# Attention's arena laid out anew, soft units 6 to 8 asked for in its last blocks, the result's zero rows written behind the first gathers

### What does this kernel compute?

```python
# 1 attention, n_global = 8 columns seen by all, n_local = 96 columns back
scores = q @ k.T / sqrt(64) - slope[h] * dist        # where is_global or is_local, else -1e9
x = softmax(scores) @ v                              # -> x [1536, 512]
# 2 soft mixture of experts, 4 slots an expert
logits = x @ phi                                     # [1536, 32]
slot_input = softmax(logits, axis=0).T @ x
slot_out[e] = relu(slot_input[e] @ w1[e]) @ w2[e]    # w1, w2: 8 x (512 x 1024), float32
x = softmax(logits, axis=1) @ slot_out
# 3 top-2 mixture of experts with noisy gates
noisy = x @ w_gate + log1p(exp(x @ w_noise)) * noise
for e in range(8):
    out[rows of e] += gate * (relu(x[rows of e] @ w1[e]) @ w2[e])
```

### What does the change do?

Attention's buffers are ordered so that those free early lie low in the arena: the raw q and k, the biases of heads 0 to 5, then q, k and v of the even pairs. The biases of heads 6 and 7 lie further up. The six early units are loaded after pairs -1 to 4 without the pair left out before. Unit 6 is asked for once all q and k are transposed, unit 7 once the logits of the last pair but one are there, unit 8 in two halves, behind the heads of the last pair but one and behind all heads. The zero rows, 3 MB in two writes during attention before, are one write, issued when the fourth gather of the top-2 layer has arrived, ahead of the load of unit 22 (`up3`), which no longer waits for `c4_ready`.

```diff
+    EARLY_HALF = 5
...
-        v_own[0], v_win[0], qT[0], kT[0] = view(2, QB, HD), view(2, QB - 2, HD), view(S), view(QB, WIN)
-        bias8 = view(H, BCOLS)
-        assert GENERAL_AT <= top[0] - 2 * BCOLS
+        bias_low = view(H - 2, BCOLS)
+        qT[0], kT[0], v_own[0], v_win[0] = view(S), view(QB, WIN), view(2, QB, HD), view(2, QB - 2, HD)
+        assert top[0] >= EARLY_HALF * UNIT // 2
+        general_from = top[0]
         prob = [view(2, WIN) for _ in range(4)]
         probT = [view(2, 2, P) for _ in range(2)]
-        v_win[1], v_own[1], qT[1], kT[1] = view(2, QB - 2, HD), view(2, QB, HD), view(S), view(QB, WIN)
+        v_win[1] = view(2, QB - 2, HD)
+        bias_high = view(2, BCOLS)
+        general_end = X_AT - QB * WIN - S - 2 * QB * HD
+        top[0] = general_end
+        v_own[1], qT[1], kT[1] = view(2, QB, HD), view(S), view(QB, WIN)
+        def bias_of(h):
+            return bias_low[:, h, :] if h < H - 2 else bias_high[:, h - H + 2, :]
...
-            return 2 if n > 2 * E + RING2 else 1
+            return 2 if n > 2 * E + RING2 or n == EARLY + 2 else 1
...
-        ZERO_AFTER = (PAIRS - 1, NPAIR - 4)
...
                 for h in range(halves(n)):
-                    if h:
+                    if h and n == EARLY + 2:
+                        sp.wait_ge(heads_ready, UPB * B)
+                    elif h:
                         sp.wait_ge(unit_loaded[slot_of(n)], loaded(n) - 16)
...
-            UNIT_AFTER = [p for p in range(-1, NPAIR - 2) if p != PAIRS - 1]
+            UNIT_AFTER = range(-1, EARLY - 1)
...
-                if p in ZERO_AFTER:
-                    sp.wait_ge(zeros_made, 1)
-                    part = ZERO_AFTER.index(p)
-                    first, end = [TT * n // len(ZERO_AFTER) for n in (part, part + 1)]
-                    sp.dma_start(out.rearrange("(n p) d -> p n d", p=P)[:, first:end, :],
-                                 zero_row[:].unsqueeze(1).to_broadcast([P, end - first, DM])).then_inc(rows_zeroed, 16)
...
-            sp.wait_ge(heads_ready, UPB * B - QB)
             sp.wait_ge(qk_transposed, 3 * NPAIR)
...
+                if n == EARLY + 1:
+                    sp.wait_ge(logits_ready, 2 * (UPB * B - QB))
                 if n == EARLY + 2:
-                    sp.wait_ge(heads_ready, UPB * B)
+                    sp.wait_ge(heads_ready, UPB * B - QB)
                 if n == EARLY + DURING:
                     sp.wait_ge(part_ready, 1)
                 if n == up3:
-                    sp.wait_ge(c4_ready, 1)
+                    sp.wait_ge(first_arrived[FIRST - 1], 16)
+                    sp.wait_ge(zeros_made, 1)
+                    sp.dma_start(out[0:N].rearrange("(n p) d -> p n d", p=P),
+                                 zero_row[:].unsqueeze(1).to_broadcast([P, TT, DM])).then_inc(rows_zeroed, 16)
...
             pool.wait_ge(tables_ready, 1)
-            pool.wait_ge(rows_zeroed, 16 * len(ZERO_AFTER))
+            pool.wait_ge(rows_zeroed, 16)
...
-                                in1=bias8[:, 2 * pp + h, n0:n0 + nb], scale=-SCALE, scalar=3.0e38,
+                                in1=bias_of(2 * pp + h)[:, n0:n0 + nb], scale=-SCALE, scalar=3.0e38,
```

More of the change, by code:

```diff
@@ L148, in attention_two_moe_layers @@
         v_own, v_win, qT, kT = [[None, None] for _ in range(4)]
-        v_own[0], v_win[0], qT[0], kT[0] = view(2, QB, HD), view(2, QB - 2, HD), view(S), view(QB, WIN)
-        bias8 = view(H, BCOLS)
-        assert GENERAL_AT <= top[0] - 2 * BCOLS
+        bias_low = view(H - 2, BCOLS)
+        qT[0], kT[0], v_own[0], v_win[0] = view(S), view(QB, WIN), view(2, QB, HD), view(2, QB - 2, HD)
+        assert top[0] >= EARLY_HALF * UNIT // 2
+        general_from = top[0]
         prob = [view(2, WIN) for _ in range(4)]
         probT = [view(2, 2, P) for _ in range(2)]
-        general_end = top[0]
-        v_win[1], v_own[1], qT[1], kT[1] = view(2, QB - 2, HD), view(2, QB, HD), view(S), view(QB, WIN)
+        v_win[1] = view(2, QB - 2, HD)
[5 more added lines that the diff above has]
+            return bias_low[:, h, :] if h < H - 2 else bias_high[:, h - H + 2, :]
         assert B > 1
@@ L160, in attention_two_moe_layers @@
         rel, col, penalty = [view(BCOLS) for _ in range(3)]
-        top[0], limit[0] = GENERAL_AT, general_end
+        top[0], limit[0] = general_from, general_end
         rel_all = view(S)
@@ L170, in attention_two_moe_layers @@
         probT_all = view(QB, P)
-        q_block = view(P)
+        q_block = sb("q_block", [P, P])[:, :]
         tmp_all, far_all, bias_all = logit_all, prob_all, loc_all
@@ L479, in _ @@
             load_v(1)
-            UNIT_AFTER = [p for p in range(-1, NPAIR - 2) if p != PAIRS - 1]
-            assert len(UNIT_AFTER) == EARLY
+            UNIT_AFTER = range(-1, EARLY - 1)
             for p in range(-1, NPAIR - 2):
@@ L944, in make_bias @@
             def make_bias(h):
-                vec.scalar_tensor_tensor(bias8[:, h, :], rel, -SLOPES[h] / SCALE, penalty, ALU.mult, ALU.add).then_inc(bias_made, 1)
+                vec.scalar_tensor_tensor(bias_of(h), rel, -SLOPES[h] / SCALE, penalty, ALU.mult, ALU.add).then_inc(bias_made, 1)
             def store_counts():
@@ L1016, in _ @@
                             assert own_steps[0] == ROUND, own_steps
+                vec.memset(credit[:, 2:3], 0.0).then_inc(logits_ready, 2 * (UPB * B - QB))
             with vec.Else():
```

### What does the profiler show before the change?

The page is one execution under the profiler, slowest core; times in us unless marked ns, Lnnn a source line. Parts: engine busy times, 40 slices in busy tenths (PEclk is TensorE's granted clock), DMA queues, the critical chain, the costliest instruction groups (busy, mean ns, idle before and its releaser), DMA issues.

```text
span 389.6 us, 8682 instructions
## 1 busy us (share of the span) xinstructions
PE 363.4 (93%) x2904; PEld 253.3 (65%) x2904; DVE 192.7 (49%) x639; ACT 170.8 (44%) x429; POOL 214.3 (55%) x422
## 2 busy tenths in 40 slices
PE   7799999999997999789799999999999999999990
PEld 6466666666564443446577877777777777777870
DVE  2699988988854010186272453523525426254210
ACT  2666777777531110151372544524525336253310
POOL 3568766667811040012356764777777576766741
PEclk9799999999999999989899999999999999999996
DMA  8987999989799999999676898776868762332542
GB/s 160 237 244 237 221 268 291 284 272 345 278 402 344 400 398 387 399 405 342 199 254 175 231 262 254 241 171 152 259 144 210 216 144 34 46 44 32 57 47 37
DMA packets 71993, 88.87 MB, mean 228 GB/s; under 512 B 41632, under 2 KB 42128, under 8 KB 71952
## 3 DMA queue, kind: packets, MB, share of 16 engines
q1 hardware_dynamic: 66464, 79.84, 62.4%
q0 software_dynamic: 5200, 8.49, 15.3%
q10 hardware_dynamic: 288, 0.00, 0.0%
HBM read 77.33 MB, written 10.99 MB: 227 GB/s over the span
## 4 chain that ended last, share of the span: by engine, by line
PE 45%; issue 21%; DVE 14%; POOL 9%; DMA 6%; ACT 1%; POOLq 1%; DVEq 1%; ACTq 0%
PE y_bank L1592 17%; PE y_bank L1595 8%; DMA weight_ring<-in_moe_w 5%; PE h_banks L1459 4%; DVE arena L1044 4%; DVE row_sum L1052 4%; PE h_banks L1581 3%; PE y_bank L1496 3%; POOL c_fetched L688 3%; PE bank L1527 2%; POOL turn_mark L560 2%; PE bank L1274 2%; PE h_banks L1274 2%; POOL out_rows L718 2%; DVE row_inv L1066 2%
## 5 line engine op out<-in xcount | busy, mean ns | idle before, releaser
L1226 DVE SCALAR_TENSOR_TENSOR hT_lo<-h_banks,hT_hi 128x512 fp32r<-128x512 f32 x56 | 38.6, 690 | 110.9 <-ACT hT_hi L879 102.9
L1592 PE MATMUL y_bank<-w_hi,hT_hi 128*128 128x512 f32 x224 | 91.6, 409 | 0.5 <-ACT hT_hi L879 0.5
L1592 PE MATMUL y_bank<-w_lo,hT_hi 128*128 128x512 f32 x224 | 88.2, 394 | 0.0
L879 ACT ACTIVATE hT_hi<-h_banks 128x512 fp32r<-128x512 f32 x56 | 33.5, 598 | 98.8 <-PE y_bank L1595 49.9
L623 POOL TENSOR_TENSOR arena<-arena,row_inv 128x512 f32<-128x512 f32 (+1 forms) x48 | 49.6, 1033 | 29.2 <-DVE row_inv L1066 27.1
L560 POOL TENSOR_TENSOR turn_mark<-turn_mark 128x1 f32<-128x1 f32 x135 | 42.0, 314 | 38.7 <-DMA out_rows<-arena,add_row 14.0
L1595 PE MATMUL y_bank<-w_hi,hT_lo 128*128 128x512 f32 x224 | 59.9, 389 | 0.0
L795 ACT ACTIVATE arena<-arena,neg_max 128x256 f32<-128x256 f32 (+1 forms) x96 | 46.3, 483 | 26.8 <-DVE neg_max L1044 25.8
L718 POOL DMA_INDIRECT out_rows<-arena,add_row x28 | 44.9, 1605 | 14.1 <-issue 14.1
L1592 PEld LDWEIGHTS y_bank<-w_hi,hT_hi 128*128 128x128 f32 x224 | 44.2, 197 | 10.9 <-issue 2.7
L1592 PEld LDWEIGHTS y_bank<-w_lo,hT_hi 128*128 128x128 f32 x224 | 42.8, 191 | 7.9
(11 more groups left out here) (196 smaller groups left out, 499.3 us busy)
## 6 DMA issues: line engine op xcount, KB each, us to landing
weight_ring<-in_moe_w SPq DMA_DIRECT2D x15, 2048.0 KB, 11.1
weight_ring<-in_moe_w SPq DMA_DIRECT2D x24, 1024.0 KB, 6.7
arena<-in_moe_w SPq DMA_DIRECT2D x5, 2048.0 KB, 11.9
arena<-in_q SPq DMA_DIRECT2D x16, 192.0 KB, 6.1
arena<-in_k SPq DMA_DIRECT2D x16, 192.0 KB, 5.4
arena<-in_v SPq DMA_DIRECT2D x8, 384.0 KB, 4.1
out_rows<-zero_row SPq DMA_DIRECT2D x2, 1536.0 KB, 10.7
out_rows<-arena,add_row POOLq DMA_INDIRECT x28
```

The costliest lines, as they stand in the source:

```text
L1226: vec.scalar_tensor_tensor(hidden_of(hT_lo, half), h_banks[half][:, :, 0:FR], 0.0, hidden_of(hT_hi, half), ALU.max, ALU.subtract).then_inc ...
L1592: mm(y_of(i), hT_hi[:, n, :], w[e % 2][:, n, :], start=(n == 0 and w is w_hi), stop=False)
```

### What were the times without the change?

| | before |
|---|---|
| time, median of 3 (lowest to highest) | 391.09 us (390.13 to 392.59) |
| span of the profiled execution | 389.6 us |
| TensorE busy | 363.4 us, 93% |
| VectorE / ScalarE / GpSimd busy | 192.7 / 170.8 / 214.3 us |
| DMA | 88.87 MB, mean 228 GB/s |
| chain that ended last, by engine | PE 45%, issue 21%, DVE 14%, POOL 9%, DMA 6% |

### Faster or slower?

New time over old: 1.028, so slower.

The changed kernel took 406.5 us (401.4 to 408.18, median of 4 runs), the kernel before 390.66 us beside it; the ratio is 1.028, with a 95% interval of 1.018 to 1.039. The changed kernel is slower, by 1.8 to 3.9%.

The account below looks back on a forecast made before the run. Weight DMA paces the soft layer; in the top-2 layer GpSimd's path delays TensorE, which alone sets the pace behind that. +5 us from GpSimd, less about 0.5 us in front, gives 395.6 us, range 390.8 to 400.0 us.

Parts of the forecast that it names:

- The front part gains nothing: Soft layer: units landing some 5 us earlier only lengthen the DMA's idle before the part_ready gate; worth 0 to 1 us.
- The zeros land near 201 us and the fifth copy to `c4` is ready at 208.5 us: Top-2 layer: 3.1 MB of zeros take about 10 us from 191 us, making c4 ready 5 us later.
- GpSimd's shift is about 5 us and stays 5 us: Top-2 layer: TensorE loses about 2 us at once, nearly all the shift by 254 us, and gives nothing back; +5 us.
- a shorter load queue: Strongest way to the other side: zeros land fast, GpSimd's additions finish sooner, soft layer gains a microsecond; 390.5 us.
- The wait of GpSimd for the zeros is the cause: Top-2 layer: GpSimd's first gather waits for the zeros, so it goes on at about 201 us; +5 us from GpSimd.
- the sign of the forecast: Whole kernel: slower, at 395.6 us; chance of slower by over 1% 0.56, within 1% 0.38, faster by over 1% 0.06.

### Why the prediction had the direction right and the size wrong

The forecast was 395.6 us, 5 us more than before; measured were 406.5 us, 15.8 us more than the 390.66 us beside it.

The main cause: the change puts 3 MB of zeros ahead of the load of unit 22 in SyncE's queue, just before the stretch in which GpSimd adds finished tiles to the result. The weight loads run late from there on and are worked off against the additions. In the changed kernel the first half of unit 22 landed at 206.1 us, 14.9 us later than before. Asking for unit 22 13 us late in the kernel before, with nothing else changed, made it land 13.0 us later and took 404.6 us, a ratio of 1.032 (1.026 to 1.038), where the whole change took 406.5 us, 1.028 (1.018 to 1.039).

- **The front part gains nothing: right.** The prediction said that units landing earlier only lengthen the idle of the DMA ahead of `part_ready`, worth 0 to 1 us. After the change the DMA moved 0 GB/s from 122 to 123 us and 44 GB/s in the two microseconds behind, and the front part alone, with zeros and unit 22 as before, measured 0.998 (0.994 to 1.002) of the time before.
- **The zeros land near 201 us and the fifth copy to `c4` is ready at 208.5 us: right to within 1.4 us.** They landed at about 202.1 us (GpSimd went on at 202.24 us) and the copy ended at 209.9 us; TensorE waited 2.95 us for it, where about 2 us were forecast. One row was misread on the way, without effect on the sum: 197.8 us is the copy of the second gather's row numbers, and the gather itself started at 198.80 us.
- **GpSimd's shift is about 5 us and stays 5 us: this step failed.** It took GpSimd's cycle per tile from the trace before and moved it as a block. The cycle isn't a property of GpSimd: each addition waits for the one before it to land, and the landing depends on what else the DMA engines carry. In the changed kernel the additions behind a pair of loads landed after 7.6 to 8.9 us, those behind a single load after 5.2 to 6.5 us. With unit 22's load late and nothing else changed, six additions in a row landed after 8.3 to 9.2 us, and after 4.9 us (median) later in the same kernel, where few loads are left. GpSimd's waits for its additions from 180 to 300 us went from 8.9 us to 19.1 us in the changed kernel, and TensorE's waits for copies to `c4` from 1.0 us to 11.2 us. The prediction had even called a shorter load queue a possible help; the loads were the same, only later, and so they met the additions.
- **The wait of GpSimd for the zeros is the cause: only a part.** A write of the same 3 MB to a tensor that nobody reads or waits for, with GpSimd's loop on time at 189.6 us, took 405.3 us, ratio 1.037 (1.026 to 1.047). So the sign of the forecast came out right by a path that the loss doesn't need, and that is partly luck. GpSimd's late start by itself, with the loads as before, took 394.6, 396.0, 401.9 and 402.8 us in its four runs; how much it adds in general stays open. In the changed kernel it made the first wait, of 2.95 us. The two costs don't simply add up, since the late loads without the late start already come up to the whole.
- **TensorE's clock was not in the sum at all.** Behind waits of 2.95 and 3.23 us it was granted half of its clock: 0.50 from 210 to 214 us and from 268 to 272 us, the lower of the two levels (1.2 GHz), and 512-column matmuls started every 0.43 us instead of every 0.23 us. Over 204 to 280 us the mean was 0.91, not 1.00, which is 6.8 us, some 0.9 us of it inside the waits. With 10.2 us more of waits for copies to `c4` that is about 16 us, for a difference of spans of 16.8 us. The page "TensorE: Matmul & The Clock Gate" of the Trainium skill (Part 1, What's actually happening) gives 1.2 GHz for an idle or cold TensorE and 2.4 GHz for a busy or warm one. The rows agree, with stretches at 0.50 and at 1.00.

Additions and loads in flight slow each other. In the kernel before, the second load of a pair issued ahead of all additions landed in 7.6 us; with unit 22's load late and nothing else changed, beside additions, the second loads of six pairs landed in 8.9 to 10.1 us. One of them was issued at 215.3 us and landed at 224.7 us, and the addition issued behind it, at 215.5 us, landed at 224.3 us, so that it was not held until the loads ahead of it had landed. The page "DMA: Bandwidth & Descriptors" of the Trainium skill (Queues, rings and completion order) says that an engine takes turns between its queues, a packet at a time. These times don't contradict it, but no run here was made to separate taking turns from standing in line.

What stays open: what a kernel would take whose loads are as late but never go out in pairs. The times above say that its additions would land sooner, but it was not run. With unit 22 late and nothing else changed the step of pairs and additions holds for six tiles, as both end together and so start together; that pairs form is read from the program and not tested. It also isn't settled how far each run's share of waits and clock makes the spread of 401.4 to 408.2 us.

### What carries over to other kernels?

A transfer moved to a "free" place in a queue delays everything queued behind it; ask first which later stretch will have to take the delayed loads, and what latency-bound chain of transfers lives there. A cycle read from a trace holds only for the traffic it was read in: where each step waits for a DMA to land, price it at the landing time under load (here up to 9.2 us against 4.9 us). When an experiment undoes a change, its smallest companion edits must go back too; here a request 4.5 us later stayed in one, which took 1.017 of the time before, where without it and on another chip the ratio was 0.998.

### What did the runs show of the hardware?

An indirect addition of a 128-row tile to DRAM landed in 4.9 us (median) in a quiet stretch, in 5.2 to 6.5 us behind a single weight load of 1 MB, and in 7.6 to 9.2 us behind two of them. A 3 MB write of zeros, from issue at 191.17 us, landed in 10.9 us, with a weight load queued behind it. A wait of TensorE of 2.95 us was followed by half of the clock for about 6 us; the clock fell about 2 us into the wait (1.00 from 208 to 209 us, 0.52 from 209 to 210 us). Waits of 1.92 and 2.79 us in the same execution were followed by the full clock. With unit 22's load late and nothing else changed, a wait of 2.93 us ended at full clock, and the fall to about 0.5 came a microsecond later, at 229 us.
